# Routed rows of the query steps: half of them scaled by ScalarE a step later instead of VectorE

**Profiler page.** One profiled execution on the slowest core, in us unless ns is written; L12 is line 12 of the kernel. 1 busy time (PEld: TensorE's weight loads), 2 busy tenths in 40 slices (PEclk: granted clock), 3 DMA queues, 4 the chain that ended last, 5 costly groups with the idle time before them and its releaser, 6 DMA issues.

```text
span 1462.5 us, 46673 instructions
## 1 busy us (share of the span) xinstructions
PE 1364.0 (93%) x14154; PEld 1061.0 (73%) x14155; DVE 1067.7 (73%) x4203; ACT 884.9 (61%) x2491; POOL 566.4 (39%) x609
## 2 busy tenths in 40 slices
PE   8898798887899999999999999899999999999995
PEld 7788688776576767676767677677777777777773
DVE  4359899988888888888888888765655555555553
ACT  5367465645577777677767676555555555455552
POOL 1006567667633333333333333333333333333333
PEclk9999898977999999999999999999999999999997
DMA  5855564332411222222222111221111111111110
GB/s 172 231 182 176 155 203 129 104 106 72 148 50 58 72 59 71 60 71 55 71 60 56 44 44 52 79 77 48 51 45 49 49 44 47 43 51 47 47 51 25
DMA packets 78619, 118.99 MB, mean 81 GB/s; under 512 B 13071, under 2 KB 44537, under 8 KB 78537
## 3 DMA queue, kind: packets, MB, share of 16 engines
q1 hardware_dynamic: 58553, 74.01, 17.9%
q0 software_dynamic: 19840, 43.99, 9.4%
q10 hardware_dynamic: 144, 0.00, 0.0%
HBM read 77.59 MB, written 41.01 MB: 81 GB/s over the span
## 4 chain that ended last, share of the span: by engine, by line
PE 51%; DVE 29%; issue 11%; ACT 4%; DVEq 3%; DMA 2%; POOL 0%; ACTq 0%; SPq 0%; POOLq 0%
PE ps L1822 7%; PE ps L1823 7%; PE ps L1824 7%; PE ps L1804 7%; PE ps L1806 7%; PE ps L1805 7%; DVE arena L1444 5%; PE ps L1593 2%; PE ps L1747 2%; DVE arena L1305 2%; DVEq L1359 1%; PE ps L1618 1%; ACT W L633 1%; DVE W L922 1%; PE ps L1667 1%
## 5 line engine op out<-in xcount | busy, mean ns | idle before, releaser
L785 ACT ACTIVATE arena<-ps 128x512 f16<-128x512 f32 x736 | 431.9, 598 | 361.0 <-PE ps L1806 354.5
L1444 DVE SCALAR_TENSOR_TENSOR arena<-ps,arena 128x512 f16<-128x512 f32 x736 | 494.7, 686 | 188.9 <-ACT arena L785 177.0
L1822 PE MATMUL ps<-W,arena 128*128 x2944 | 537.4, 221 | 15.9 <-DVE arena L1444 13.9
L1823 PE MATMUL ps<-W,arena 128*128 x2944 | 536.1, 221 | 0.0
L1824 PE MATMUL ps<-W,arena 128*128 x2944 | 535.8, 221 | 0.0
L1822 PEld LDWEIGHTS ps<-W,arena 128*128 128x128 f16 x2944 | 288.3, 98 | 93.2 <-issue 35.0
L1823 PEld LDWEIGHTS ps<-W,arena 128*128 128x128 f16 x2944 | 288.3, 98 | 60.1
L573 POOL DMA_INDIRECT sorted<-arena,posi x184 | 180.2, 979 | 335.1 <-DVE posi L1015 285.3
L573 POOL DMA_INDIRECT out<-kT,posi x184 | 179.0, 973 | 328.0 <-DVE posi L1388 275.7
L1824 PEld LDWEIGHTS ps<-W,arena 128*128 128x128 f16 x2944 | 288.5, 98 | 0.0
L1804 PE MATMUL ps<-arena,W 128*128 128x512 f16 x736 | 280.5, 381 | 6.4 <-DVE arena L1305 3.1
(11 more groups left out here) (252 smaller groups left out, 2054.6 us busy)
## 6 DMA issues: line engine op xcount, KB each, us to landing
arena<-sorted SPq DMA_DIRECT2D x96, 260.0 KB, 2.6
W<-in_k SPq DMA_DIRECT2D x28, 384.0 KB, 3.8
W<-in_v SPq DMA_DIRECT2D x28, 384.0 KB, 5.0
W<-in_q SPq DMA_DIRECT2D x28, 384.0 KB, 5.5
wst<-in_moe_w SPq DMA_DIRECT2D x16, 512.0 KB, 4.4
wst<-in_moe_w POOLq DMA_DIRECT2D x16, 512.0 KB, 4.6
sorted<-padrow SPq DMA_DIRECT2D x18, 260.0 KB, 3.0
sorted<-arena,posi POOLq DMA_INDIRECT x184
```

Source lines behind the costliest of these rows:

```text
L785: act.activation(hh[c], ps[:, c % 4, :], ACT.Relu).then_inc(f.hhi, 1)
L1444: STT(hl[c], ps[:, c % 4, :], 0.0, hh[c], ALU.max, ALU.subtract).then_inc(f.hlo, 1)
L1822: mm(out, hh[c][:, at], wh, start=first, stop=False, skip_group_check=True)
L1823: mm(out, hh[c][:, at], wl, start=False, stop=False, skip_group_check=True)
```

**Old kernel.**

| what | us |
| --- | --- |
| time, median of 3 | 1461.65 |
| the profiled execution's own time | 1464.21 |
| its span in the trace | 1462.5 |
| TensorE (PE) busy | 1364.0 |
| VectorE (DVE) busy | 1067.7 |
| ScalarE (ACT) busy | 884.9 |
| GpSimd (POOL) busy | 566.4 |
| first and last start of the instruction that writes the scaled rows (L1115, 60 times) | 97.2 and 369.6 |
| its shortest, median and longest duration | 0.545, 0.546, 0.550 |

**Computes.**

```python
a2k = sm(agents, k)                 # softmax with scale 1/sqrt(128), 49 agents, 2 x 11456 tokens
agent_v = a2k @ v
x = sm(q, agents) @ agent_v         # the attention's output, 22912 rows of 128
# first of two routed layers, 8 experts: one expert for each row, gate from normalized rows
xn = x / (norm(x) + 1e-6); en = emb / (norm(emb) + 1e-6)
logits = xn @ en.T / tau
idx = argmax(logits); gate_w = softmax(logits)[idx]
y = gate_w * (relu(x @ w1[idx]) @ w2[idx])
# second routed layer: logits = y @ w_gate, again argmax, gate, two products
```

**Modification.** For each unit VectorE writes the scaled rows of the first half only. The second half's rows are written by ScalarE as three activations of one tile each, at the end of its next step (an even one). They get a semaphore of their own, and everything that waited for both halves now waits for both semaphores: GpSimd's scatter, VectorE before it overwrites the factor, and TensorE before it writes a bank again. For the last unit, ScalarE's part lies in the first group of the first routed layer.

```diff
+            def odd_rows(t):
+
+                act.wait_ge(RT[0].k, t + 1)
+                if t >= SLOTS:
+                    act.wait_ge(RT[0].scat[t % SLOTS], 16 * UT * (t // SLOTS))
+                for c in range(HT):
+                    last = act.activation(rowq[:, t % SLOTS, HT + c, 0:D], out_tile(2 * t + 1, c), ACT.Copy,
+                                          scale=t4[:, 2, HT + c:HT + c + 1])
+                last.then_inc(s_rows_odd, 1)
...
                 if 0 <= g - 2 < HALVES:
                     p_copy(g - 2)
+                if g % 2 == 0 and 0 <= (g - 6) // 2 < UNITS:
+                    odd_rows((g - 6) // 2)
...
             def last_exps(c):
 
+                if c == 2:
+                    odd_rows(UNITS - 1)
...
-                for h in (2 * t, 2 * t + 1):
-                    at = h % 2 * HT
-                    TT(rowq[:, t % SLOTS, at:at + HT, 0:D],
-                       ps[:, out_bank(h), 0:HT * X].rearrange("p (c k) -> p c k", k=X)[:, :, 0:D],
-                       bc_e(t4[:, 2, at:at + HT], D), ALU.mult).then_inc(RT[0].rows, 1)
+                TT(rowq[:, t % SLOTS, 0:HT, 0:D],
+                   ps[:, out_bank(2 * t), 0:HT * X].rearrange("p (c k) -> p c k", k=X)[:, :, 0:D],
+                   bc_e(t4[:, 2, 0:HT], D), ALU.mult).then_inc(RT[0].rows, 1)
...
                 if t:
-                    dve.wait_ge(RT[0].rows, 2 * t)
+                    dve.wait_ge(RT[0].rows, t)
+                    dve.wait_ge(s_rows_odd, t)
...
                 if h >= 3:
-                    pe.wait_ge(RT[0].rows, min(h - 2, HALVES))
+                    pe.wait_ge((RT[0].rows, s_rows_odd)[(h - 3) % 2], (h - 3) // 2 + 1)
```

More of the change, by code:

```diff
@@ L270, in agent_attention_and_two_routed_ffns @@
         block = ctx.enter_context(nc.Block())
+        s_rows_odd = sem("s_rows_odd")
         s_passed = sem("s_passed")
@@ L547, in _ @@
                 slot = t % SLOTS
-                pool.wait_ge(RT[0].rows, 2 * t + 2)
+                pool.wait_ge(RT[0].rows, t + 1)
+                pool.wait_ge(s_rows_odd, t + 1)
                 pool.wait_ge(RT[0].pos, t + 1)
@@ L1878, in last_units @@
                 if c == 3:
-                    pe.wait_ge(RT[0].rows, HALVES - 2)
+                    pe.wait_ge(RT[0].rows, UNITS - 1)
+                    pe.wait_ge(s_rows_odd, UNITS - 1)
                 if c == 4:
-                    pe.wait_ge(RT[0].rows, HALVES)
+                    pe.wait_ge(RT[0].rows, UNITS)
+                    pe.wait_ge(s_rows_odd, UNITS)
                 if c == 5:
```

**Outcome.** Faster: a run takes 0.50% less time than it did.

The changed kernel takes 1455.24 us, the median of five runs (1451.20 to 1457.76), against 1461.65 us (1460.36 to 1464.26): 6.4 us less. The ratio of the runs is put at 0.9950, interval 0.9933 to 0.9967; it is not the quotient of the two medians. Run once more on the chip of the first four experiments it took 1455.38 us against 1464.02 us, ratio 0.9937 (0.9913 to 0.9961), 8.6 us less. The runs of the changed kernel lie up to 6.6 us apart, and each interval holds both ratios, so 6.4 and 8.6 us aren't told apart.

What follows compares the result with a forecast made beforehand. VectorE was taken to set the pace in the query steps, with TensorE ending some. 1461.65 - 9.7 + 0.3 gave about 1452.2 us, 8 times in 10 between 1446.5 and 1458.5; chances 0.83 faster, 0.11 within 0.2%, 0.06 slower.

Steps and rivals of the forecast that it cites:

- What leaves VectorE: Query steps: one of two row products per unit goes, about 0.50 us each, 29 of 30 there, together 14.6 us.
- How much of it comes through: Query steps: two thirds of 14.6 us, 9.7 us, is gained, since TensorE and not VectorE ends some steps.
- What the move costs: Last unit's three copies among the first group's relus may cost 0.3 us; new waits elsewhere are met when reached.
- ScalarE takes the copies in: Query steps: three added copies, some 0.8 us a unit, fit into ScalarE's stop for VectorE, 2.35 us in the step shown.
- The strongest way to a slower kernel: Copies delay ScalarE's query or weights' copy for TensorE by 0.3 us in each of 30 units: 1465.5 us; chance slower 0.06.
- The rest moves up by as much as the steps gain: Behind the query steps: the routed layers begin 9.7 us earlier and stay bound by TensorE as before.

Runs made afterwards that it cites:

- the first four experiments: Changed kernel with VectorE's load given back, 1466.77 us; kernel before plus one product, 1475.14; changed kernel with second half's rows unwritten from seventh unit, 1473.79; changed kernel repeated, 1455.38.
- A kernel with the same program up to there: Changed kernel with the second half's rows written by nobody from the seventh unit on; 1473.79 us, but only the first two stretches can be read.

**Why the prediction held, and which of its terms were off.**

The prediction was 1452.2 us, 9.4 us less than before; measured were 6.4 us less, and 8.6 us in the second session. The intervals are 4.8 to 9.8 us and 5.7 to 12.7 us, so the forecast lies in both. The main cause is the one it named, and it is shown: VectorE sets the pace in most of the query steps, and taking one row product of 128x384 off it in each of 30 units shortens them. With that product given back to VectorE, and the rest of the change kept, the kernel took 1466.77 us in place of 1455.38 us, 11.4 us more; with a further one added to the kernel before it took 1475.14 us in place of 1464.02 us, 11.1 us more. Merely placing it a step later, still on VectorE, took 1466.40 us, against 1463.54 us for the kernel before in that session.

- **What leaves VectorE** was put at 14.6 us, 29 times half of the 1.01 us that the pair of products took. This term was too large. The products' busy time fell by 13.9 us over all 30 units (30.3 to 16.4), 0.46 us each; 28 units lie in the query steps, where VectorE's whole busy time fell by 12.3 and 12.6 us in the two profiles after, and it rose by 12.8 us when a product was added. A pair of overlapping instructions was halved; one alone lasts 0.55 us, so the second had added 0.46 us to the pair. The Trainium skill, ScalarE: Activation LUTs, section What ACT_TABLE_LOAD costs, states such an overlap for ScalarE's activations, about 93 ns between back-to-back ones; here it is seen on VectorE, 0.08 us in the pair (twice 0.546 less 1.01).
- **How much of it comes through** was put at two thirds, because TensorE was thought to end some of the steps. The reason holds, but the share was too small for the query steps: they became 10.1 and 11.5 us shorter in the two profiles after, for 12.3 and 12.6 us less of VectorE's work, and 9.9 us longer for 12.8 us more, so about eight to nine tenths. Over the whole kernel it was 11.4 of 13.2 us where the product was given back (VectorE's busy time 1068.35 against 1055.17) and 11.1 of 14.2 us where one was added. The prediction read VectorE's wait for scores from 220 us on only, 5.4 us in 150 us; over all the query steps it was 24.1 us. After the change it was 26.6 and 25.7 us, more by 2.5 and 1.6 us, where 2.2 and 1.1 us of what left VectorE didn't shorten the steps. The Trainium skill, Perfetto Trace Analysis, section Identifying the Most-Contended Engine, states that matmul busy time isn't a good measure of how close TensorE is to the most it can do, because pipelined matmuls look smaller in the trace. The traces here don't show that reason, only that TensorE's busy time (240 of 277 us) didn't tell it from VectorE's (244), while adding and removing VectorE's work did.
- **What the move costs** was put at 0.3 us, with all new waits met when they are reached. Whether that holds for the changed kernel is open. Two kernels that keep VectorE's old load and write the second half's rows, or copy its bank, a step later ended 2.8 and 2.9 us above the kernel before (ratios 1.0015, 0.9999 to 1.0030, and 1.0026, 1.0013 to 1.0038); only the second is clear of noise. In the second of them TensorE stood 2.6 us for the last unit's second half before it could go on with the first routed layer, against 0.4 us before; in the changed kernel, where ScalarE writes that half, this stop is at most 0.9 us. No run shows what the changed kernel pays for its later mark. The largest wait for it in its profiles is 2.3 us, in four or five stops of TensorE's rank products.
- **ScalarE takes the copies in**: right. It was given 20.3 us more to do in the query steps, and its waiting for VectorE's subtraction fell from 77.2 to 56.7 us over the query steps. The work was put at 0.8 us a unit and was 0.86 us. With 15 to 16 us of it left out the steps were 1.7 and 3.1 us shorter than in the two profiles of the changed kernel, which differ by 1.4 us themselves, so a small cost isn't excluded. One visible price, TensorE's wait of 3.5 us for the copy of the turned weights, was removed by a small change of order (to 0.4 us), and the time went from 1455.38 to 1454.33 us, within the runs' spread. The strongest way to a slower kernel, 0.3 us lost in each unit behind ScalarE's copies, did not come about. Its price of 1465.5 us didn't follow from its own terms either: 30 times 0.3 us is 9 us, which cancels the forecast gain of 9.4 us and adds nothing to the time before.
- **The rest moves up by as much as the steps gain**: in the first pair of profiles it did not quite. The steps gained 10.1 us, the span 6.4 us: 2.4 us were lost in a part with the same code, where TensorE was granted 0.89 of its clock in place of 0.93, and 1.3 us behind the steps. A kernel with the same program up to there began its query steps at 77.3 us, as the kernel before did at 77.1 us, so the first loss can't be put down to the change. The 1.3 us rest on one profile of the kernel before.

The two errors on VectorE's side partly cancel: 14.6 us times two thirds gives 9.7 us, where 13.9 us times eight tenths gives 11.1 us. That the forecast of 9.4 us came within 3 us of one measured gain and within 1 us of the other is in part this luck. Which term accounts for what is left can't be said, as the two gains themselves differ by 2.2 us.

**What to carry to other kernels.**

In a stretch where two engines look equally busy, ask who waits for whom, and ask it over the whole stretch: VectorE waited 24 us of 277 for TensorE, and about eight tenths of each instruction taken from it, or added to it, was felt. Adding one instruction to the engine that is suspected settles the question directly. Size an instruction that follows its like by what it adds to the pair (0.46 us here), and not by its duration (0.55 us) or by half of the pair. A wait that shows on an engine that isn't the pace setter, like TensorE's 3.5 us for a ScalarE copy, may be worth nothing. And moving an instruction a step later without taking it off its engine can cost something (2.9 us here); look then at the last unit, where nothing is left to hide the delay: one stop of 2.6 us stood there.

**What the runs showed of the hardware that was not expected.**

One activation of 128x128 out of PSUM took 354 ns where its scale is a column of values, one for each partition, and 277 ns where it sums squares with a fixed scale (median and mean, profile after):

```profile
L729 ACT ACTIVATE W<-ps,t x90: 350/354/380, 101.7 to 361.6; 128x128 f32<-128x128 f32 x90
```

```profile
L715 ACT ACTIVATE W<-ps 128x128 f32<-128x128 f32 x180 | 47.0, 277 | 2.1 <-PE ps L1731 2.1
```

The Trainium skill, ScalarE: Activation LUTs, section What ACT_TABLE_LOAD costs, states about 93 ns for such an operand; the difference here is 77 ns, somewhat less. With the source in SBUF, in the routed layers of the same profile, it is 92 ns:

```profile
L791 ACT ACTIVATE arena<-arena,t 128x128 f32<-128x128 f32 x184 | 58.4, 390 | 1.2 <-DVE t L996 1.2
L677 ACT ACTIVATE arena<-arena 128x128 f32<-128x128 f32 x184 | 54.0, 298 | 0.0
```

In both pairs the two instructions also differ in their function, so that the operand alone makes the difference isn't shown. Three in a row took 0.86 us and not three times 0.354 us: they overlap by 0.10 us each time.

The same code ahead of the query steps took from 75.2 to 79.5 us, with TensorE's mean granted clock at 0.95 in the fastest and 0.89 and 0.91 in the slowest. That is 4.3 us between profiles, two thirds of the whole gain of this change, a reason to compare stretch by stretch before a difference of spans is put down to an edit.
